# GpSimd mixes each chunk's tokens in two halves of two token rows instead of one pass over four

**Profile.** One profiled execution on the slowest core, in us unless ns is written; L12 is line 12 of the kernel. 1 busy time (PEld: TensorE's weight loads), 2 busy tenths in 40 slices (PEclk: granted clock), 3 DMA queues, 4 the chain that ended last, 5 costly groups with the idle time before them and its releaser, 6 DMA issues.

```text
span 1209.4 us, 14562 instructions
## 1 busy us (share of the span) xinstructions
PE 1185.8 (98%) x5208; PEld 973.0 (80%) x5208; DVE 814.8 (67%) x778; ACT 746.2 (62%) x815; POOL 355.1 (29%) x216
## 2 busy tenths in 40 slices
PE   7798999999999999999999999999999999999998
PEld 5586888888888888888888888888888888888887
DVE  7877775766767666675766767666676766766555
ACT  3365757666575665757666575665756656575675
POOL 5725060240704206061250704307061250700000
PEclk9999999999999999999999999999999999999999
DMA  7231112011110211112010110211112010100001
GB/s 194 61 98 37 27 40 64 26 49 26 51 51 26 66 35 49 26 39 62 26 49 26 47 54 26 63 39 49 26 39 62 26 49 26 39 26 27 14 17 36
DMA packets 44642, 54.24 MB, mean 45 GB/s; under 512 B 4116, under 2 KB 32914, under 8 KB 44624
## 3 DMA queue, kind: packets, MB, share of 16 engines
q1 hardware_dynamic: 44624, 54.01, 14.7%
HBM read 36.29 MB, written 17.69 MB: 45 GB/s over the span
## 4 chain that ended last, share of the span: by engine, by line
PE 92%; DVE 5%; ACT 1%; DMA 0%; POOL 0%; issue 0%; SPq 0%; POOLq 0%; ACTq 0%
PE hidden L516 46%; PE y_b L545 9%; PE y_b L546 9%; PE y_a L552 9%; PE y_a L551 9%; PE y_a L550 9%; DVE hid_lo L952 1%; DVE hidden L913 1%; ACT hid_hi L810 1%; DVE up_b_lo L832 1%; DVE up_a_lo L832 1%; DMA xw<-in_x_dram 0%; PE turn L585 0%; DVE dn L345 0%; PE turn L589 0%; DVE dn L344 0%
## 5 line engine op out<-in xcount | busy, mean ns | idle before, releaser
L952 DVE TENSOR_TENSOR hid_lo<-hidden,hid_hi 128x1024 fp32r<-128x1024 f32 x254 | 311.0, 1225 | 242.0 <-ACT hid_hi L810 242.0
L810 ACT ACTIVATE hid_hi<-hidden 128x1024 fp32r<-128x1024 f32 x254 | 260.8, 1027 | 329.3 <-DVE hidden L913 200.8
L284 POOL TENSOR_TENSOR mix<-xw,wk 128x768 f32<-128x768 f32 x15 | 23.3, 1554 | 684.8 <-DVE wk L859 681.8
L916 DVE SCALAR_TENSOR_TENSOR hidden<-act,hidden 128x1024 f32<-128x1024 f32 x129 | 157.5, 1221 | 98.7 <-ACT act L785 96.7
L516 PE MATMUL hidden<-in_a_hi,up_a_hi 128*128 128x512 f32 x510 | 200.8, 394 | 12.2 <-DVE hid_lo L952 11.6
L545 PE MATMUL y_b<-hid_hi,dn 128*128 128x512 f32 x512 | 199.5, 390 | 1.2 <-DVE dn L345 1.2
L546 PE MATMUL y_b<-hid_lo,dn 128*128 128x512 f32 x512 | 199.3, 389 | 0.0
L552 PE MATMUL y_a<-hid_lo,dn 128*128 128x512 f32 x512 | 199.2, 389 | 0.0
L550 PE MATMUL y_a<-hid_hi,dn 128*128 128x512 f32 x512 | 199.2, 389 | 0.0
L551 PE MATMUL y_a<-hid_hi,dn 128*128 128x512 f32 x512 | 199.2, 389 | 0.0
L516 PE MATMUL hidden<-in_b,up_b_lo 128*128 128x512 f32 x510 | 199.0, 390 | 0.0
(11 more groups left out here) (100 smaller groups left out, 1140.9 us busy)
## 6 DMA issues: line engine op xcount, KB each, us to landing
xw<-in_x_dram SPq DMA_DIRECT2D x14, 960.0 KB
raw_b<-squares_out SPq DMA_DIRECT2D x60, 96.0 KB, 2.2
out_dram<-staged SPq DMA_DIRECT2D x15, 384.0 KB, 2.4
squares_in<-prod SPq DMA_DIRECT2D x56, 96.0 KB, 2.0
squares_out<-ya SPq DMA_DIRECT2D x15, 256.0 KB, 2.0
raw_a<-squares_in SPq DMA_DIRECT2D x14, 256.0 KB, 2.8
raw_d<-in_moe_w_out_dram SPq DMA_DIRECT2D x8, 384.0 KB, 6.2
raw_a<-in_moe_w_in_dram SPq DMA_DIRECT2D x8, 256.0 KB, 4.9
```

The source lines that it names most:

```text
L284: ops.tensor_tensor(dst, src, w, ALU.mult).then_inc(done, 1)
L810: nc.scalar.activation(hid_hi[:, s % 2, :], hidden[:, s % 2, :], ACT.Copy).then_inc(s_hi, 1)
L916: nc.vector.scalar_tensor_tensor(out=h, in0=a, scalar=-1.0, in1=h, op0=ALU.add, op1=ALU.max).then_inc(done, 1)
L952: nc.vector.tensor_tensor(hid_lo[:, s % 2, :], h, hid_hi[:, s % 2, :].bitcast(f32), ALU.subtract).then_inc(s_lo, 1)
```

**Starting point.**

- time before, median of 3: 1212.63 us (1212.58 to 1213.23)
- the profiled execution's own time, and its span: 1211.23 us, 1209.4 us
- TensorE (PE) busy: 1185.8 us, 98%
- VectorE (DVE) busy: 814.8 us, 67%
- ScalarE (ACT) busy: 746.2 us, 62%
- GpSimd (POOL) busy: 355.1 us, 29%, 216 instructions
- products of `mix_taps`, 128x768: 105, mean 1554 ns (first tap) and 1626 ns
- sums of `mix_taps`, 128x768: 90, mean 1938 ns

**Computes.**

```python
w = np.exp(weight_gen - max over taps); w = w / (sum over taps + 1e-9)      # (2, 4096, 8, 7)
x_unf = x_pad[:, idx, :].reshape(B, S, K, H, group)                         # K = 7 taps, H = 8, group = 24
x = np.einsum('bshk,bskhg->bshg', w, x_unf).reshape(8192, 192)
h = x @ moe_w_in;  x = np.maximum(0.01 * h, h) @ moe_w_out                  # leaky ReLU MLP
h = x @ moe2_w_in; out = np.where(h > 0, h, np.exp(np.minimum(h, 0)) - 1) @ moe2_w_out   # ELU MLP
```

**Modification.**

`mix_taps` is called twice for each chunk from 1 on: for token rows 0 and 1, then for rows 2 and 3. The order of taps, the temporaries and the waits inside a call are the same; the semaphore `s_mul` counts 26 instructions for each chunk in place of 13. The mixing of chunk 0 is as before.

```diff
-                mix_taps(pool, nc.gpsimd, 0, J, s_mul, MIX_STEPS * (c - 1), (prod, prod2))
-
-                pool.wait_ge(s_mul, MIX_STEPS * c)
+                for n in (0, 1):
+                    mix_taps(pool, nc.gpsimd, n * J // 2, (n + 1) * J // 2, s_mul, MIX_STEPS * (2 * (c - 1) + n), (prod, prod2))
+
+                pool.wait_ge(s_mul, 2 * MIX_STEPS * c)
                 nc.gpsimd.sem_inc(s_mix, 1)
```

**Forecast.** VectorE was taken to set the pace while GpSimd mixes chunks 1 and 2, TensorE elsewhere. Terms 4.8 - 1.2 + 3.2 gave 6.8 us less: 1206.0 us, range 1203.3 to 1210.3.

**Effect.** Faster: a run takes 0.79% less time than it did.

The changed kernel took 1203.45 us (median of 6 runs, 1202.49 to 1203.83), the kernel before 1212.76 us in 6 runs (1212.17 to 1213.75): ratio 0.9921, 95% interval [0.9908, 0.9934]. That is 9.3 us or 0.8% faster, more than the forecast 6.8 us.

A forecast was written before the change was run, and what follows sets the result against it.

The forecast's parts named there:

- The main cause: In the mixing of chunks 1 and 2, half the columns should halve VectorE's wait for a GpSimd instruction of 1.55 or 1.84 us.
- The turns: VectorE operations on SBUF tensors and GpSimd instructions alternate whole, so VectorE waits for the rest of 1.55 or 1.84 us.
- the term for chunk 1: Mixing of chunk 1, 29 to 54 us: 4.8 us off the chain, less 1.2 us for the third dn pair.
- VectorE's eight operations in chunk 1's mixing: Four wait for a whole instruction (0.8 us less each), four for part (0.4 us less each): 4.8 us less.
- the third dn pair falls into the mixing: The pair at 55.42 us, after chunk 1's mixing, falls into it as VectorE gets ahead: 1.2 us more.
- chunk 2, as TensorE sees it: Mixing at 83 to 107 us: five waits lose 3.9 us, of which TensorE's own pace leaves some 3.2 us.
- 8 us to spare: 13 more gaps a chunk push the mixing's end by under 1 us, with 8 us left before its transposes.
- 0.35 us as the own part of a GpSimd instruction on 192 columns: Read from 192-column instructions every 1.0 to 1.1 us beside 0.7 us operations: size counts, not a fixed cost.
- some 0.6 us behind GpSimd's instruction: In the mixing windows, a slowed VectorE operation on SBUF tensors ends this long after the GpSimd instruction running beside it.
- The strongest way to the other side: A fixed 0.7 us per half: waits stay, longer mixing catches more VectorE operations, time near 1216 us; slower given 0.05.

**Why the prediction was right in its mechanism and too small in its sum.**

**The main cause holds.** The time falls because a GpSimd instruction on half the columns holds up VectorE for a shorter time, where VectorE sets TensorE's pace: an operation on 128x512 that took 2.33 us takes 1.35 to 1.50 us. In the mixing of chunks 1 and 2 TensorE's waits for VectorE fell from 12.7 us (7.0 + 1.2 + 4.5) to 4.3 us (3.1 + 1.2). Halves in chunk 1 alone gave 0.43% and in chunk 2 alone 0.33%, of 0.79% in all; halves in chunks 3 to 15 alone gave 0.07%, with an interval that holds zero. The turns were shown twice: VectorE's subtraction for `dn` (the remainders of the second weights) on 128x512 took 2.33 us beside whole tiles, 1.35 to 1.50 us beside halves, 1.01 to 1.08 us beside quarters and 0.68 us alone; and with VectorE's own subtractions cut in two and GpSimd's tiles whole, which adds turns, operations of 0.42 us took 1.76 to 2.02 us each and the kernel 1217.3 us.

The Trainium skill says the same of these two engines (SBUF — State Buffer, "Who interferes with whom"): a VectorE instruction with two SBUF inputs contends with a GpSimd instruction that reads SBUF, and the ports that the two share are an exclusive lock. The traces agree: `hidden`, in PSUM, stayed at 1.22 us throughout, and a split `up_lo` of 0.42 us took 1.76 us.

**The failed step is the term for chunk 1.** The sum was 4.8 - 1.2 us for chunk 1 and 3.2 us for chunk 2, 6.8 us in all; 9.3 us were measured. Chunk 1 was put at 3.6 us: TensorE's waits for VectorE fell by 5.1 us there, 1.6 us of slower clock went that the sum left out, and a wait of 1.8 us came that it had put at nothing. By the medians, halves in chunk 1 alone took 6.0 us off the kernel before and halves in chunk 2 alone 4.0 us. Term by term:

| term | forecast | measured in the traces |
|---|---|---|
| VectorE's eight operations in chunk 1's mixing | 4.8 us less | 5.3 us less (14.48 to 9.14 us) |
| the third dn pair falls into the mixing | 1.2 us more | 1.0 us more (1.10 to 2.13 us) |
| chunk 2, as TensorE sees it | 3.2 us less | 3.3 us less (4.5 to 1.2 us) |
| a slower clock after TensorE's long wait | not in the sum | 1.6 us less |
| the transposes wait for the end of the mixing | none, "8 us to spare" | 1.8 us more |

As TensorE sees it, chunk 1 gave 8.2 - 3.1 = 5.1 us of waits for VectorE, not 4.8 - 1.2 = 3.6 us. The debts did not simply add up: the third dn pair's 1.0 us fell in a step that ends in the wait for the transposes anyway. With 1.6 us of clock and 1.8 us of new wait, chunk 1 gave 4.9 us and chunk 2 3.3 us: 8.2 us of the 8.8 us by which the two traces differ once x is there. Of the last 0.6 us, 0.25 us lies ahead of the mixing of chunk 1 (from GpSimd's first product to TensorE's matmul behind its last wait there it is 19.63 us before, at 27.80 us, and 19.38 us after). Another 0.2 us is an estimate: one wait fewer is left in chunk 2, and a wait costs some 0.2 us more than its row says (the matmuls on either side of the 2.61 us start 3.00 us apart, where 0.23 us is usual). The rest, and the 0.5 us to the medians, I have not placed.

**The spare time was misjudged.** I had said that 13 more gaps would push the mixing's end by under 1 us, with 8 us to spare. The mixing lasts 3.1 us longer. I took 0.8 and 0.95 us for a half product and sum, and they are 0.86 and 1.01 us against 1.54 and 1.84 us for whole ones: some 0.17 us of each instruction does not depend on its size. 14 products and 12 sums of these durations take 2.3 us more than 7 and 6 whole ones, most of the 3.1 us. The reading behind it was wrong: I took 0.35 us as the own part of a GpSimd instruction on 192 columns and concluded that there is no fixed cost, but beside quarters such a product takes 0.53 us and a sum 0.60 us. And the spare time was measured against a TensorE that was itself held up: the transposes' turn came at 61.9 us before and would have come at 56.4 us after. What the change gives to the one path it takes from the slack of the other. With quarters in every chunk this becomes the bound: the same wait is 9.1 us, some 1.6 us of slower clock follow it, and the kernel takes 1208.4 us.

One more reading was loose, without harm to the sum: a slowed VectorE operation does not always end some 0.6 us behind GpSimd's instruction, but 0.54 us behind it for 128x512 and 0.28 us for 128x256, a little less than the 0.68 and 0.42 us that each takes alone.

**The clock was missed.** Behind the wait of 2.61 us the matmuls of the kernel before start 0.43 us apart, at 1.2 GHz, for 3.3 us; after 28 us the changed kernel has no wait left that is longer than the 1.8 us before the transposes, and no such stretch. The row was in reach (the granted clock of that part is under 1). But it isn't a fixed price: the kernels with halves in chunk 2 alone and in chunks 3 to 15 alone have the same first 60 us and the same wait of 2.62 us, and in the first the slow stretch follows (matmuls 0.43 us apart behind 57.3 us), in the second it doesn't (0.23 us apart). That second trace took 1208.15 us, the least of this kernel's ten executions (median 1211.57 us), and the kernel before took 1209.0 to 1210.0 us in 5 of 29 executions and 1211.8 to 1215.0 us in the other 24. So most executions may hold the slow stretch, but no trace of the quick ones of the kernel before shows it, and how much of the median it makes is open.

**The strongest way to the other side**, a fixed cost of 0.7 us for each half, did not come: it is 0.17 us.

**What to carry to other kernels.**

Where VectorE's operations on SBUF tensors run beside GpSimd's, the length of one GpSimd instruction is VectorE's wait, whatever the total: cut GpSimd's instructions where VectorE sets the pace, and leave VectorE's whole. Each cut cost 0.17 us of GpSimd here (32.4 us more of busy time for 195 more instructions), so cut only in the stretch that pays and look for who waits for the end of GpSimd's work, against the time at which it will be wanted after the gain: halves for the first taps of chunk 1, quarters for chunk 2 and whole tiles elsewhere took 1199.8 us, where halves everywhere took 1203.5 us and quarters everywhere 1208.4 us.

**What the runs showed of the hardware.**

- A whole wait can cost more than four times the operation: 128x256 on VectorE took 0.42 us alone and 1.76 to 2.02 us in turn with GpSimd's 128x768.
- GpSimd's product took 0.53, 0.86 and 1.54 us on 192, 384 and 768 columns: about 0.18 us and 1.8 ns a column, a fit to these three.
- After the same idle time of 2.6 us TensorE's clock fell to 1.2 GHz for about 3 us in two traces of three, and behind a wait of 2.9 us in the kernel before it did not fall.
